# Weight splits spread over a tile list by a running bound, and the last tile's row choice made mid-list

### What does this kernel compute?

```
x   = attention(q, k, v)                    # (2, 768, 512), sparse window
e   = argmax(x @ w_gate), or the expert of the token before (local gate)
y   = p[e] * (relu(x @ w1[e]) @ w2[e])      # 8 experts, 512 -> 1024 -> 512
out = sigmoid(xr @ w_r) * (relu(xk @ w_k)**2 @ w_v)   # xk, xr mix y with the row before
```

### Which lines change?

`step_mode` is now set by a running bound: expert e's tile for splitting the weights of e + 1 is its first tile, or two tiles after the split before, whichever is later, but at most its last tile. Expert 0 is included, so that expert 1's weights are split inside tile 0. The twelve picks are made in three operations. The row list is copied before the step tables, the three `spread` products move from GpSimd to VectorE, and the clearing of `y_out` moves forward. The last tile's row choice is made on VectorE after the first twelve tiles instead of after the list.

```diff
-        def over_list(engine, tiles, list_tile):
+        def over_list(engine, tiles, list_tile, midway=None):
             with engine.Fori(0, NT) as t:
                 list_tile(t)
+            if midway is not None:
+                midway()
...
-        FIRST_SPLIT = 2
+        SPLIT_EVERY = 2
...
+            nc.gpsimd.memset(y_out, 0.0).then_inc(out_cleared, 1)
...
-                if t == 0:
-                    pool.wait_ge(parts_set, 3)
-                    for w in range(3):
-                        nc.gpsimd.tensor_tensor(out=spread[:, 2 + w, :, :], in0=in_tile, in1=per_tile(tok_parts[:, w, :]), op=ALU.mult).then_inc(shares_set, 1)
-                    nc.gpsimd.memset(y_out, 0.0).then_inc(out_cleared, 1)
...
+            set_x_hi(0)
             act.wait_ge(routing_done, 1)
-            split_hi(1, range(FIRST_SPLIT), 32)
-
-            set_x_hi(0)
-            split_hi(1, range(FIRST_SPLIT, PIECES), 32)
...
-            for j in range(NT):
-                ts(pick[:, j, :], slot_iota, slot_at[:, 0, j:j + 1], None, ALU.is_equal).then_inc(picks_set, 1)
+            PICKS = NT // 3
+            for j in range(0, NT, PICKS):
+                tt(pick[:, j:j + PICKS, :], slot_iota.rearrange("p (o t) -> p o t", o=1).to_broadcast([P, PICKS, P]),
+                   slot_at[:, 0, j:j + PICKS].rearrange("p (j o) -> p j o", o=1).to_broadcast([P, PICKS, P]), ALU.is_equal).then_inc(picks_set, PICKS)
...
+            dve.wait_ge(map_done, 1)
+            nc.vector.tensor_copy(rows_i[:, 1:1 + MAPS], map_bank).then_inc(map_set, 1)
+
+            ahead(stt(out=due_from, in0=e_iota, scalar=-float(SPLIT_EVERY), in1=r_start, op0=ALU.mult, op1=ALU.add))
+            link(stt(out=due_to, in0=e_iota, scalar=-float(SPLIT_EVERY), in1=r_cum, op0=ALU.mult, op1=ALU.add))
+            link(ts(due_to, due_to, -1.0, None, ALU.add))
+            link(nc.vector.tensor_tensor_scan(due_at, due_from, due_to, -float(STEPS * SPLIT_EVERY), ALU.max, ALU.min))
+            link(stt(out=due_at, in0=e_iota, scalar=float(SPLIT_EVERY), in1=due_at, op0=ALU.mult, op1=ALU.add))
+            link(tt(r_step[:, 0:STEPS, :], t_iota[:, 0:STEPS].rearrange("p (t o) -> p t o", o=1).to_broadcast([P, STEPS, E]),
+                    due_at.rearrange("p (o e) -> p o e", o=1).to_broadcast([P, STEPS, E]), ALU.is_equal))
+            ahead(nc.vector.reduce_sum(r_due, r_step[:, 0:STEPS, :], AX_X))
...
+            link(stt(out=step_mode[:, :], in0=step_mode[:, :], scalar=1.0, in1=r_due, op0=ALU.add, op1=ALU.mult))
...
+            for w in range(3):
+                tt(spread[:, 2 + w, :, :], in_tile, tok_parts[:, w, :].rearrange("p (j o) -> p j o", o=1).to_broadcast([P, NT, MAPS]), ALU.mult).then_inc(shares_set, 1)
             nc.vector.sem_inc(routing_done, 1)
...
-            split_lo(1, range(FIRST_SPLIT), None)
             set_x_lo(0)
             dve.wait_ge(gain_done, 1)
             nc.vector.tensor_copy(gains[:, :], gain_bank).then_inc(gain_set, 1)
-            split_lo(1, range(FIRST_SPLIT, PIECES), None)
...
+            def pick_last():
+                nc.vector.tensor_copy(last_row[:, :], rows_i[:, bass.ds(tiles, 1)]).then_inc(last_row_set, 1)
+                dve.wait_ge(last_row_set, 1)
+                ts(last_pick[:, :], chunk_iota[:, :], last_row[:, 0:1], None, ALU.is_equal).then_inc(last_pick_set, 1)
+
+            over_list(dve, tiles, list_tile, pick_last)
...
-            nc.vector.tensor_copy(last_row[:, :], rows_i[:, bass.ds(tiles, 1)]).then_inc(last_row_set, 1)
-            dve.wait_ge(last_row_set, 1)
-            ts(last_pick[:, :], chunk_iota[:, :], last_row[:, 0:1], None, ALU.is_equal).then_inc(last_pick_set, 1)
...
-            pe.wait_ge(picks_set, NT)
             for j in range(NT):
+                if j % (NT // 3) == 0:
+                    pe.wait_ge(picks_set, j + NT // 3)
```

More of the change, by code:

```diff
@@ L173, in attention_moe_mix @@
         r_stepe = part(STEPS + 1)
-        r_next = part(STEPS + 1)
+        r_due = part(STEPS)
+        due_from = part(E)
+        due_to = part(E)
+        due_at = part(E)
         r_past = part(STEPS)
@@ L1199, in _ @@
             link(nc.vector.reduce_sum(r_stepe, r_step, AX_X))
+            dve.wait_ge(map_done, 1)
[8 more added lines that the diff above has]
+            ahead(nc.vector.reduce_sum(r_due, r_step[:, 0:STEPS, :], AX_X))
+            ahead(ts(r_past, r_stepe[:, 0:STEPS], float(E), None, ALU.is_ge))
+            ahead(nc.vector.tensor_copy(step_e[:, :], r_stepe[:, 0:STEPS]))
+            link(ts(step_mode[:, :], r_stepe[:, 0:STEPS], 1.0, None, ALU.add))
+            ahead(ts(step_slot[:, :], step_e[:, :], 1, None, ALU.bitwise_and))
+            link(ts(step_mode[:, :], step_mode[:, :], 1, None, ALU.bitwise_and))
+            ahead(stt(out=step_slot[:, :], in0=r_past, scalar=2.0, in1=step_slot[:, :], op0=ALU.mult, op1=ALU.add))
+            link(stt(out=step_mode[:, :], in0=step_mode[:, :], scalar=1.0, in1=r_due, op0=ALU.add, op1=ALU.mult))
+            link(stt(out=step_mode[:, :], in0=r_past, scalar=3.0, in1=step_mode[:, :], op0=ALU.mult, op1=ALU.add))
+            nc.vector.sem_inc(steps_set, 1)
             link(nc.vector.tensor_copy(tok_parts[:, 0, :], tok_p[:, :]))
@@ L1225, in split_lo @@
                 for n in ns:
-                    if n not in POOL_PIECES or before is None:
-                        dve.wait_ge(w_hi_split, n + 1 if before is None else before + (n + 1))
+                    if n not in POOL_PIECES:
+                        dve.wait_ge(w_hi_split, before + (n + 1))
                         tt(w_lo[s][:, piece(n)], raw[:, piece(n)], w_hi[s][:, piece(n)], ALU.subtract).then_inc(w_split[n], 1)
@@ L1274, in _ @@
             tiles = dve.value_load(end_i[0:1, E - 1:E], min_val=NT, max_val=STEPS)
-            over_list(dve, tiles, list_tile)
+            def pick_last():
[3 more added lines that the diff above has]
+            over_list(dve, tiles, list_tile, pick_last)
             def chunk_t(c):
```

### What did one profiled run look like?

One profiled execution on the slowest core, in us unless ns is written; L12 is line 12 of the kernel. 1 busy time (PEld: TensorE's weight loads), 2 busy tenths in 40 slices (PEclk: granted clock), 3 DMA queues, 4 the chain that ended last, 5 costly groups with the idle time before them and its releaser, 6 DMA issues.

```text
span 567.3 us, 9186 instructions
## 1 busy us (share of the span) xinstructions
PE 527.6 (93%) x2890; PEld 437.0 (77%) x2891; DVE 341.8 (60%) x632; ACT 255.9 (45%) x540; POOL 195.0 (34%) x215
## 2 busy tenths in 40 slices
PE   8799999979469999999989989977999999999997
PEld 7588888873357888787867867865988988988986
DVE  3377767853785122847585684188438738738781
ACT  4466676531043224654663773287443343343420
POOL 6136004320041122645464563270414414414400
PEclk9799999989768999999999999997999999999999
DMA  9978556960028111738387588120100300300101
GB/s 165 246 185 184 110 108 169 323 247 1 0 82 291 37 54 39 277 138 294 135 305 275 165 321 294 37 94 18 58 1 0 111 0 0 111 0 1 57 0 55
DMA packets 71859, 70.72 MB, mean 125 GB/s; under 512 B 51008, under 2 KB 51024, under 8 KB 71824
## 3 DMA queue, kind: packets, MB, share of 16 engines
q1 hardware_dynamic: 66016, 54.80, 32.6%
q0 software_dynamic: 3824, 12.35, 6.1%
q10 hardware_dynamic: 1984, 3.15, 1.7%
HBM read 58.74 MB, written 11.54 MB: 124 GB/s over the span
## 4 chain that ended last, share of the span: by engine, by line
PE 71%; DVE 13%; ACT 6%; issue 5%; SPq 2%; DMA 1%; DVEq 1%; ACTq 0%
DVE w_lo L1228 7%; PE bank_a L1560 7%; PE bank_a L1562 7%; PE bank_a L1561 7%; PE bank_c L1560 5%; PE bank_c L1561 5%; PE bank_c L1562 5%; PE bank_b L1433 4%; PE bank_b L1561 4%; PE bank_b L1560 4%; PE bank_b L1562 4%; PE bank_c L1447 4%; ACT w_hi L849 4%; PE bank_c L1446 3%; PE bank_t L1423 2%
## 5 line engine op out<-in xcount | busy, mean ns | idle before, releaser
L1228 DVE TENSOR_TENSOR w_lo<-mix_w,w_hi 128x1024 fp32r<-128x1024 f32 x50 | 80.9, 1661 | 2.6 <-ACT w_hi L849 2.6
L849 ACT ACTIVATE w_hi<-mix_w 128x1024 fp32r<-128x1024 f32 x64 | 64.7, 1054 | 28.9 <-DVEq L1221 21.1
L784 ACT ACTIVATE region<-region,neg_max 128x256 f32<-128x256 f32 (+1 forms) x96 | 46.3, 483 | 34.0 <-DVE neg_max L1018 33.9
L1560 PE MATMUL bank_a<-w_hi,xe_hi 128*128 128x512 f32 x128 | 52.8, 413 | 3.1 <-DVE xe_lo L1232 3.1
L1560 PE MATMUL bank_c<-w_hi,hid_hi 128*128 128x512 f32 x128 | 53.1, 415 | 2.7 <-DVE hid_lo L1245 2.7
L1562 PE MATMUL bank_a<-w_hi,xe_lo 128*128 128x512 f32 x128 | 51.2, 400 | 0.0
L1561 PE MATMUL bank_a<-w_lo,xe_hi 128*128 128x512 f32 x128 | 51.2, 400 | 0.0
L1562 PE MATMUL bank_c<-w_hi,hid_lo 128*128 128x512 f32 x128 | 50.4, 394 | 0.0
L1561 PE MATMUL bank_c<-w_lo,hid_hi 128*128 128x512 f32 x128 | 50.4, 393 | 0.0
L1042 DVE COPY region<-bank_b 128x512 f32<-128x512 f32 (+1 forms) x48 | 31.0, 645 | 31.8 <-PE bank_b L1433 29.9
L749 POOL TENSOR_TENSOR region<-region 128x384 f32<-128x384 f32 x32 | 28.1, 882 | 61.9 <-ACT region L936 55.4
(11 more groups left out here) (284 smaller groups left out, 1266.3 us busy)
## 6 DMA issues: line engine op xcount, KB each, us to landing
mix_w<-in_moe_w SPq DMA_DIRECT2D x64, 512.0 KB, 5.3
region<-in_q SPq DMA_DIRECT2D x16, 192.0 KB, 3.7
region<-in_k SPq DMA_DIRECT2D x16, 192.0 KB, 4.2
region<-in_v SPq DMA_DIRECT2D x16, 192.0 KB, 2.9
x_rows<-x_tok POOLq DMA_DIRECT2D x4, 768.0 KB, 5.9
out<-region SPq DMA_DIRECT2D x12, 256.0 KB, 2.0
region<-y_tokens ACTq DMA_DIRECT2D x9, 256.0 KB, 2.9
mix_w<-in_moe_w_k SPq DMA_DIRECT2D x4, 512.0 KB, 4.9
```

Of the source, the lines that this page charges most:

```text
L784: nc.scalar.activation(src, src, ACT.Exp, bias=neg_max[:, c:c + 1], scale=-1.0, accum_out=row_sum[:, c:c + 1]).then_inc(probs_ready, 1)
L849: nc.scalar.activation(w_hi[s][:, piece(n)], raw[:, piece(n)], ACT.Copy).then_inc(w_hi_split, 1)
L1228: tt(w_lo[s][:, piece(n)], raw[:, piece(n)], w_hi[s][:, piece(n)], ALU.subtract).then_inc(w_split[n], 1)
L1560: mm(out, lhs[0], rhs[0], start=first, stop=False)
```

### How fast was the old version?

| what | value |
|---|---|
| median of three runs | 570.39 us (570.0 to 571.77) |
| profiled execution | 569.01 us, span 567.3 us |
| PE / DVE / ACT / POOL busy | 93% / 60% / 45% / 34% of the span |
| w_lo on DVE, one piece (L1228) | 1661 ns, 50 times |
| w_hi on ACT, one piece (L849) | 1054 ns, 64 times |
| hid_lo on DVE, 128x512 (L1245) | 691 ns |
| granted TensorE clock, 168 to 176 us, then 176 to 189 us | 0.65, then 1.00 |

### What happened to the run time?

The kernel now needs 1.1% less time.

The changed kernel takes 563.78 us (563.5 to 564.51, four runs), the kernel before 570.19 us beside it: a ratio of 0.989, with a 95% interval of 0.9867 to 0.9913. That is 6.4 us less, inside the range of the prediction. The spans of the two profiled executions differ by 5.4 us.

The account below looks back on a forecast made before the run. The prediction took TensorE to bound the kernel where the change acts. Its terms, 2.5 + 1.5 + 2.2 - 0.6 + 2.5 = 8.1 us off, led to a forecast of 562.3 us, between 558.5 and 566.5.

Parts of the forecast that it names:

- Start: Start of the tile list: 2.5 us off without the stage splitting expert 1's weights, 1.5 us from an earlier row list.
- the first term: Before the first product: without two split pieces of expert 1, x_hi and x_lo directly follow the turning; some 2.5 us off.
- the second term: Routing: three picks take 2.1 us, not 3.2, and the row list's copy moves up; about 1.5 us of 2 gets through.
- The clock: Tile 0: a TensorE clock that rises sooner could add up to 2 us of gain, outside the sum.
- The feared case: First two tiles: low clock lasts through both, costing some 18 us, kernel about 578 us; chance of slower overall 0.03.
- Middle: Tiles 8 and 9, 11 and 12: neighbouring splits lose 2.9 us per pair; parting one pair was taken as 2.2 us.
- tile 0's split: Tile 0: splitting expert 1's weights inside this tile gives about 0.6 us back.
- one pair is parted, the other stays: Middle of the list: the new bound parts the splits in tiles 8 and 9, those in 11 and 12 stay neighbours; 2.2 us.
- End: End of the list: TensorE's 3.0 us wait for the row choice; earlier choice and split in tile 14 remove about 2.5 us.

### Why was the prediction right, and where its steps failed?

**The main cause of the gain is the spread of the weight splits over the list.** It frees VectorE at the two places where its w_lo pieces held TensorE up: two neighbouring split tiles, and the end of the list. With the row choice behind the list in both, the kernel took 562.6 us with spread splits and 568.7 us with each split in its expert's last tile (late splits, from here on). In the traces of these two, the stretch with tiles 8 and 9 differs by 2.4 us and the end of the list by 4.4 us, of which about 0.7 are the clock; 0.9 us are given back, because the last split now lies in tile 14 and delays tile 15. With the row choice mid-list in both, the spread was worth 2.9 us (566.7 us without it, 563.8 with it), because there the earlier choice alone already takes 2.0 us off the kernel with late splits (568.7 to 566.7) and puts 1.2 us on the one with spread splits (562.6 to 563.8). The second cause is the new order of the routing, which brings tile 1 some 2 to 3 us earlier; with it, but with late splits and the choice behind the list, the kernel took 568.7 us instead of 571.0. The mid-list row choice delays tile 12's ReLU by 2 us.

**Start, predicted 2.5 + 1.5 us: the size of the first term was wrong.** The prediction said that x_hi and x_lo follow the turning of x directly once the stage with two pieces of expert 1 is gone, and that this saves some 2.5 us. From TensorE's rank product in routing (ahead of all that the change touches) to the first product of the list the time fell by 2.45 us in all (19.85 to 17.40), not by 4.0. With the stage put back into the changed kernel, the first product came only 0.38 us later. So in the new order the stage does not hold it; the old order without the stage was not run, so what its removal alone would have given stays open. The turned x came 1.5 us earlier, as the second term said (15.21 to 13.71 us behind the rank product), though not quite as it said: the three picks took 2.72 us, not 2.1, and the row list's products, which now wait for GpSimd's second `spread` product (1.05 us, 0.61 before), start 1.1 us earlier; most of the rest comes from the row list's copy, which no longer waits its turn. Which of these moves matters most was not tried one by one. The stage itself was late before because the step tables ahead of it were late: the VectorE timeline of the kernel before shows one operation of a chain whose others take 0.2 us:

```profile
160.20 0.18 DVE L1214 SCALAR_TENSOR_TENSOR step_mode<-step_mode,region 128x19 int32<-128x19 int32 x1
160.41 3.03 DVE L1216 TENSOR_SCALAR region<-region 128x19 f32<-128x19 f32 x1
163.48 0.18 DVE L1217 TENSOR_SCALAR step_slot<-step_e 128x19 int32<-128x19 int32 x1
```

GpSimd was at work on the `spread` products and the clearing of `y_out` from 161.19 to 163.41 in the same trace, and the operation ended with them, at 163.44. That they held it is argued from these times; no run moved them alone. The change takes that work off GpSimd there, and the step tables are done at about 160.8 instead of 164.1. What the prediction did not have is the floor beneath: behind x_lo TensorE needs 1.7 us more to enter the list (164.8 to 166.47), and in these the stage hides: with it put back, x_lo ends at 166.2 and the first product follows at 166.42. The Trainium skill, page "SBUF — State Buffer", section "Who interferes with whom", states that VectorE's tensor_scalar can take a port pair that it shares with GpSimd, and that the one that comes second is blocked, not slowed. The trace agrees in part: 3.03 us for an operation of 19 columns, ended within 0.1 us of GpSimd's last. But it began at 160.41, 0.8 us before the first of GpSimd's products and beside its issue of an indirect load, and beside such an issue an operation of the same kind and size took 0.17 us in the changed kernel; those 0.8 us are not explained.

**The clock, predicted as up to 2 us on top, came out as about 1 us, and not surely.** At the low clock (1.2 GHz) the products in tile 0 start 0.43 us apart, at the high one (2.4 GHz) 0.23. The timeline by windows (window, its length, busy us by engine, then the granted clock, DMA share and GB/s) of the changed kernel and, behind it, of the kernel with the choice at the end, whose instructions are the same up to there:

```profile
157.00:167.00 10.00, 7.05 (x71) 5.51 (x68) 6.09 (x30) 0.60 (x1) 2.79 (x3) 0.83 0.20 55
```
```profile
157.00:167.00 10.00, 7.75 (x55) 5.95 (x56) 5.27 (x27) 1.11 (x2) 2.96 (x4) 0.67 0.19 55
```

One had 0.83 granted, the other 0.67, and tile 1 came 1.1 us earlier in the first (35.43 and 36.52 us behind the rank product). That is not the change's doing. The feared case, the low clock through two whole tiles for some 18 us, did not come: it ended within tile 0 in every profiled execution.

**Middle, predicted 2.2 us for one parted pair less 0.6 for tile 0's split: the size was right, and a term was missing.** From tile 1's ReLU to tile 11's the time fell by 2.67 us; with the spread alone undone the same stretch took 2.29 us more. Tile 0's split cost what was said: from tile 0's ReLU to tile 2's 25.30 us, where two tiles without a split took 24.64 before. The step "one pair is parted, the other stays" failed at the other pair: tiles 11 to 13 took 30.63 us instead of 28.68. The row choice had been counted only where it was taken away, at the end. Where it was put, it has a wait of its own that VectorE's queue must pass, and the 2 us of jump and register loads for tile 12, which the last w_lo piece had covered, lay bare. With the choice behind the list, tiles 11 to 13 took 28.90 us. How much of the 2 us stays went with TensorE's clock behind the delay: 1.7 us in the changed kernel, 0.2 with late splits. The Trainium skill, page "Perfetto Trace Analysis", section "DVE / Act Engine Instruction", states that the queue's front end goes on to the next instruction as soon as it has handed one over, before the engine has run it. The trace agrees: with the choice at the end the queue loads tile 12's registers from 322.8 on, while the w_lo piece is at work until 324.1.

**End, predicted 2.5 us: right in size, wrong in what brings it.** From tile 15's ReLU to the first addition the time fell by 3.68 us, less the 0.89 us of tile 14's split: 2.8 us. The prediction gave it to the earlier row choice and the earlier split together. It is the split alone: with the choice back behind the list and the splits spread, the stretch took 11.35 us, as with both changes (11.36). With the choice mid-list and the split in tile 15 it took 13.37 us.

So the total lay in the range, 6.4 us against 8.1, and in part by luck. At tile 1 the start's gain was 3.10 us, near the 3.4 that 4.0 less 0.6 for tile 0's split make, but 1.1 of it are the clock's chance: the kernel with the same instructions and the lower clock gained 2.0. The spread did at least what was said of it; too much was booked for the stage (about 1.5 us at the first product) and nothing for the new place of the row choice (1.7 us here). From the first addition on, the kernels whose list ended earlier took 0.3 to 0.9 us longer (2.45 in the one that began that stretch at the low clock). In three of them, the changed kernel among them, TensorE's trace has a second wait of about 0.8 us for a ReLU of ScalarE in the first chunk, which the kernel before has not; what delays that ReLU was not tried.

### What carries over to other kernels?

Where an engine has a burst of work that fits into any of several steps, put the bursts apart and keep them out of the last step: the gain is at neighbouring bursts and at the end, where the next stage's first work waits behind the burst. Before a small job is moved off the end, look whether the engine is idle there once the burst is gone; a job with a wait of its own between two loops can lay bare the jump and the register loads there, 2 us in this kernel. And before the removal of a stage is booked at its length, look at what made it start late, and at what else the waiting engine must do before it can start.

### What was not expected of the hardware?

TensorE's clock after waits of nearly the same length can go either way. In the changed kernel and in the one with late splits, TensorE waits 3.02 and 3.07 us for tile 12's ReLU. Behind it the changed kernel was granted 0.66, the other 1.00; windows of the two, the second placed behind its later ReLU:

```profile
327.00:332.00 5.00, 4.70 (x18) 3.84 (x19) 3.54 (x4) 3.00 (x4) 0.71 (x2) 0.66 0.87 313
```
```profile
330.80:335.80 5.00, 5.00 (x28) 4.26 (x29) 3.90 (x5) 4.32 (x7) 1.68 (x3) 1.00 0.90 313
```

At the full clock tile 12 made up 1.8 us of the 2.0 (13.0 us from its ReLU to the next, where the two kernels with the choice behind the list take 14.8); at the low clock it took 14.6 us and made up 0.2. What can be made up is another wait, which a late ReLU spares. With the choice at the end VectorE's first w_lo piece of tile 12 takes 3.47 us while GpSimd works on a piece of its own (325.31 to 327.72), and TensorE waits for hid_lo behind it:

```profile
325.34 3.47 DVE L1237 TENSOR_TENSOR w_lo<-mix_w,w_hi 128x1024 fp32r<-128x1024 f32 x1
...
329.56 0.47 PE L1571 MATMUL bank_c<-w_hi,hid_hi 128*128 128x512 f32 x1 [1.60 <-DVE hid_lo L1252]
```

Behind the late ReLU GpSimd's piece is nearly done (it ends 0.3 to 0.4 us into VectorE's), VectorE's takes 1.4 us in both kernels, and TensorE has no such wait.

The end of the list shows the two outcomes too: behind a wait of 3.02 us the kernel before kept the high clock (four products in 1.56 us), behind one of 3.03 us the kernel with the new start, late splits and the choice behind the list did not (2.93 us). That kernel's ten runs lie between 565.62 and 571.36 us; whether this is what spreads them is not shown. What decides the clock was not found; a wait of this length on TensorE cost its own length and, in one of each of these two pairs, some 1.5 us more (1.6 us in tile 12, 1.4 us at the end).
